# Left-over tokens of two batches in one tile of the gated network's value half

### What does this kernel compute?

```python
def _moe2_ref(x, w_in, w_spatial, b_spatial, w_out):
    h = np.maximum(x @ w_in, 0.0)
    d_ff = h.shape[-1]
    u, v = (h[..., :d_ff // 2], h[..., d_ff // 2:])
    mu = np.mean(v, axis=-1, keepdims=True)
    var = np.mean((v - mu) ** 2, axis=-1, keepdims=True)
    v_n = (v - mu) / np.sqrt(var + 1e-06)
    v_s = np.einsum('ts,bsd->btd', w_spatial, v_n) + b_spatial[None, :, None]
    gated = u * v_s
    return (gated @ w_out).astype(np.float32)
```

### Which lines change?

The left-over tokens of batches 0 and 1, and of 2 and 3, share one tile. `xtail` holds the high parts of both batches' 64 tokens, a new `xtlow` the low parts, and the tile is made with the three matmuls per block of the other tiles, in the value half of the even batch; the odd batch's has none. ScalarE takes the ReLU straight from the two halves of the bank, the even batch's into `vr` and the odd one's into `vtail`, and VectorE no longer adds or takes a maximum. ScalarE and VectorE wait for batch 1's load ahead of the first shared tile. The loops over batches become Python loops, written out in the program of PE, ACT and DVE.

```diff
@@ -204,7 +204,8 @@
         gl = sb(pc, "gl", [P, KD, S], F32R)
         ur = sb(pc, "ur", [P, KD, S], F32)
         vh = sb(pc, "vh", [P, TILES, GF], F32R)
-        pc.enter_context(nc.sbuf_tensor("gap3", [P, 640], F32))
+        xtlow = sb(pc, "xtlow", [P, KD, P], F32R)
+        pc.enter_context(nc.sbuf_tensor("gap3", [P, 128], F32))
         wv = sb(pc, "wv", [P, KD, 2, GF], F32R)
         gt = sb(pc, "gt", [P, 2, HALF], F32)
         vtail = sb(pc, "vtail", [TAIL, GF], F32)
@@ -248,7 +249,7 @@
         w1_in = [sem(f"w1_in{i}") for i in range(4)]
         raw_in = {n: [sem(f"raw_{n}{h}") for h in range(2)] for n in "abcd"}
         u_back = [sem(f"u_back{i}") for i in range(2)]
-        x2_first = [sem(f"x2_first{i}") for i in range(3)]
+        x2_first = [sem(f"x2_first{i}") for i in range(4)]
         x2_in = sem("x2_in")
         u_out = [sem(f"u_out{h}") for h in range(2)]
         r_out = [sem(f"r_out{i}") for i in range(2)]
@@ -268,7 +269,6 @@
 
 
         dve_passed = sem("dve_passed")
-        mvar_set = sem("mvar_set")
         mix_hi = sem("mix_hi")
         mix_ready = sem("mix_ready")
         qk_done = sem("qk_done")
@@ -338,11 +338,9 @@
         x2_split = sem("x2_split")
         v_done = sem("v_done")
         v_relu = sem("v_relu")
-        tail_half = sem("tail_half")
+        tail_relu = sem("tail_relu")
         xtail_hi = sem("xtail_hi")
         xtail_split = sem("xtail_split")
-        tail_sum = sem("tail_sum")
-        tail_relu = sem("tail_relu")
         stats = sem("stats")
         var_ready = sem("var_ready")
         root_done = sem("root_done")
@@ -409,6 +407,19 @@
         def wc_loads(slot):
 
             return wc_total(slot) + 16 * (slot == (n_wc - 1) % SLOTS)
+
+        def v_tiles(b):
+
+            return b * (TILES - 1) + (b + 1) // 2
+
+        def tails(x, b):
+
+            return x.rearrange("p k (e c) -> p k e c", e=2) if b is None else (
+                tok[:].rearrange("p k (e t) -> p k e t", t=S)[:, :, b:b + 2, S - TAIL:S])
+
+        def v_tail(b):
+
+            return vr[0:TAIL, TILES - 1, :] if b % 2 == 0 else vtail[:, :]
 
         block = ctx.enter_context(nc.Block())
 
@@ -689,7 +700,7 @@
             load_x2(0, slice(3, 4), x2_first[2])
             store_x2(G - 1, 22)
             store_x2(G - 1, 21)
-            load_x2(1, slice(0, KD))
+            load_x2(1, slice(0, KD), x2_first[3])
             store_x2(G - 1, 12)
             sp.wait_ge(rk_used, len(ENTRIES))
             load_group(range(WS, n_wc))
@@ -1096,9 +1107,10 @@
                     if isinstance(b, int) and b == 0:
                         act.wait_ge(x2_first[max(k, 1) - 1], 16)
                     act.activation(x2h[:, k, :], tok[:, k, bass.ds(b * S, S)], ACT.Copy).then_inc(x2_hi, 1)
-                    if k == KD - 1:
-                        act.activation(xtail[:, :, 0:TAIL], tok[:, :, bass.ds(b * S + S - TAIL, TAIL)],
-                                       ACT.Copy).then_inc(xtail_hi, 1)
+                    if k == KD - 1 and b % 2 == 0:
+                        if b == 0:
+                            act.wait_ge(x2_first[3], 16)
+                        act.activation(tails(xtail[:], None), tails(tok, b), ACT.Copy).then_inc(xtail_hi, 1)
 
             step(B - 1, 0)
             for slot in range(SLOTS):
@@ -1175,17 +1187,19 @@
             hi_x2(0, [3])
             def relu_v(b):
                 for t in range(TILES - 1):
-                    act.wait_ge(v_done, b * TILES + t + 1)
+                    act.wait_ge(v_done, v_tiles(b) + t + 1)
                     if not (isinstance(b, int) and b == 0):
                         act.wait_ge(vn_split, b * TILES)
                     act.activation(vr[:, t, :], v_ps[t % 2][:, :], ACT.Relu).then_inc(v_relu, 1)
-                act.wait_ge(v_done, (b + 1) * TILES)
-                if not (isinstance(b, int) and b == 0):
-                    act.wait_ge(tail_sum, b)
-                else:
+                if b % 2:
+                    return
+                act.wait_ge(v_done, v_tiles(b) + TILES)
+                if b == 0:
                     for n in x2_out:
                         act.wait_ge(x2_out[n], 16 * G)
-                act.activation(vtail[:, :], v_ps[0][TAIL:P, :], ACT.Copy).then_inc(tail_half, 1)
+                for e in range(2):
+                    act.activation(v_tail(b + e), v_ps[0][e * TAIL:(e + 1) * TAIL, :],
+                                   ACT.Relu).then_inc(tail_relu, 1)
 
             def root_v(b):
                 act.wait_ge(var_ready, b + 1)
@@ -1204,7 +1218,8 @@
                     act.wait_ge(sp_done, b * 2 * KD)
                 for t in ts:
                     act.wait_ge(normed, b * TILES + t + 1)
-                    act.activation(vh[0:rows(t), t, :], vr[0:rows(t), t, :], ACT.Copy).then_inc(vn_hi, 1)
+                    x = vr[:, t, :] if t < TILES - 1 else v_tail(b)
+                    act.activation(vh[0:rows(t), t, :], x, ACT.Copy).then_inc(vn_hi, 1)
 
             def hi_g(b):
                 for n in range(2 * KD):
@@ -1228,8 +1243,8 @@
                 relu_u(0, [t + 2])
                 hi_v(0, [t])
             relu_u(0, range(TILES + 2, 2 * KD))
-            act.wait_ge(x2_in, 16 * (B - 1))
-            with act.Fori(0, B - 1) as b:
+            act.wait_ge(x2_in, 16 * (B - 2))
+            for b in range(B - 1):
                 hi_x2(b + 1)
                 hi_g(b)
                 relu_v(b + 1)
@@ -1532,10 +1547,12 @@
                     dve.wait_ge(x2_hi, b * KD + k + 1)
                     dve.tensor_tensor(x2l[:, k, :], tok[:, k, bass.ds(b * S, S)], x2h[:, k, :],
                                       ALU.subtract).then_inc(x2_split, 1)
-                    if k == KD - 1:
-                        dve.wait_ge(xtail_hi, b + 1)
-                        dve.tensor_tensor(xtail[:, :, TAIL:P], tok[:, :, bass.ds(b * S + S - TAIL, TAIL)],
-                                          xtail[:, :, 0:TAIL], ALU.subtract).then_inc(xtail_split, 1)
+                    if k == KD - 1 and b % 2 == 0:
+                        dve.wait_ge(xtail_hi, b // 2 + 1)
+                        if b == 0:
+                            dve.wait_ge(rk_lo, len(ENTRIES))
+                        dve.tensor_tensor(tails(xtlow[:], None), tails(tok, b), tails(xtail[:], None),
+                                          ALU.subtract).then_inc(xtail_split, 1)
 
             keep_pt(B - 1, 3, 0)
             keep_pt(B - 1, 3, 1)
@@ -1650,14 +1667,8 @@
                     dve.bn_stats(bst[:, t, :], vr[:, t, :]).then_inc(stats, 1)
 
                 r, t = TAIL, TILES - 1
-                dve.wait_ge(tail_half, b + 1)
-                if not (isinstance(b, int) and b == 0):
-                    dve.wait_ge(vn_split, b * TILES)
-                dve.tensor_tensor(vr[0:r, t, :], v_ps[0][0:r, :], vtail[:, :], ALU.add).then_inc(tail_sum, 1)
-                dve.wait_ge(tail_sum, b + 1)
-                dve.tensor_scalar(vr[0:r, t, :], vr[0:r, t, :], 0.0, None, ALU.max).then_inc(tail_relu, 1)
                 dve.wait_ge(tail_relu, b + 1)
-                dve.bn_stats(bst[0:r, t, :], vr[0:r, t, :]).then_inc(stats, 1)
+                dve.bn_stats(bst[0:r, t, :], v_tail(b)).then_inc(stats, 1)
                 for t in range(TILES):
                     r = rows(t)
                     if t == 0:
@@ -1679,7 +1690,8 @@
                 dve.wait_ge(newton, 5 * b + 5)
                 for t in range(TILES):
                     r = rows(t)
-                    dve.tensor_scalar(vr[0:r, t, :], vr[0:r, t, :], mvar[0:r, t, 0:1], rstd[0:r, t:t + 1],
+                    x = vr[:, t, :] if t < TILES - 1 else v_tail(b)
+                    dve.tensor_scalar(x, x, mvar[0:r, t, 0:1], rstd[0:r, t:t + 1],
                                       ALU.subtract, ALU.mult).then_inc(normed, 1)
                 if not (isinstance(b, int) and b == 0):
                     dve.wait_ge(sp_done, b * 2 * KD)
@@ -1689,7 +1701,7 @@
 
                 r, t = TAIL, TILES - 1
                 dve.wait_ge(vn_hi, (b + 1) * TILES)
-                dve.tensor_tensor(vh[r:P, t, :], vr[0:r, t, :], vh[0:r, t, :], ALU.subtract).then_inc(vn_split, 1)
+                dve.tensor_tensor(vh[r:P, t, :], v_tail(b), vh[0:r, t, :], ALU.subtract).then_inc(vn_split, 1)
 
             def gate(b, n):
                 c = slice(n % 2 * HALF, (n % 2 + 1) * HALF)
@@ -1715,11 +1727,11 @@
                     if n >= 1:
                         lo_g(b, n - 1)
 
-            dve.memset(mvar[:, :, :], 1.0).then_inc(mvar_set, 1)
-            dve.wait_ge(mvar_set, 1)
+            dve.memset(mvar[:, :, :], 1.0).then_inc(blank_set, 1)
+            dve.wait_ge(blank_set, 2)
             norm_v(0)
             dve.wait_ge(bsp_in, 16)
-            with dve.Fori(0, B - 1) as b:
+            for b in range(B - 1):
                 gates(b, True)
                 norm_v(b + 1)
             gates(B - 1, False)
@@ -2035,24 +2047,21 @@
                         pe.wait_ge(wv_in, 16 * KD)
```

(23 more changed lines are left out.)

### What did one profiled run look like?

The page is one execution under the profiler, slowest core; times in us unless marked ns, Lnnn a source line. Parts: engine busy times, 40 slices in busy tenths (PEclk is TensorE's granted clock), DMA queues, the critical chain, the costliest instruction groups (busy, mean ns, idle before and its releaser), DMA issues.

```text
span 712.4 us, 12976 instructions
## 1 busy us (share of the span) xinstructions
PE 703.4 (99%) x4624; PEld 658.8 (92%) x4624; DVE 450.3 (63%) x1028; ACT 340.4 (48%) x769; POOL 179.5 (25%) x183
## 2 busy tenths in 40 slices
PE   8999999999999999999999999999999999999998
PEld 5777777799999999999999999999898998998997
DVE  6879787898572373249868967975484354354241
ACT  7978788864452252234453444443342432432422
POOL 2698646510028708740140000000010100100100
PEclk9999999999999999999999999999999999999999
DMA  7679973155449747899275176468800100100101
GB/s 233 186 257 392 364 251 109 34 205 191 180 155 327 270 167 246 299 380 353 73 253 188 46 265 212 160 215 270 322 1 1 68 0 0 66 0 0 66 1 67
DMA packets 72145, 122.46 MB, mean 172 GB/s; under 512 B 4896, under 2 KB 43808, under 8 KB 71584
## 3 DMA queue, kind: packets, MB, share of 16 engines
q1 hardware_dynamic: 72096, 121.82, 49.2%
HBM read 74.29 MB, written 47.51 MB: 171 GB/s over the span
## 4 chain that ended last, share of the span: by engine, by line
PE 93%; DVE 5%; issue 1%; ACT 0%; DVEq 0%
PE bank L1933 8%; PE bank L1934 8%; PE bank L1935 8%; PE bank L1975 5%; PE bank L1977 4%; PE bank L1976 4%; PE bank L1775 4%; PE wide L1792 4%; PE wide L1975 3%; PE wide L1977 3%; PE wide L1976 3%; PE bank L2084 2%; PE bank L2086 2%; PE bank L2085 2%; PE bank L1900 2%; PE bank L1898 2%
## 5 line engine op out<-in xcount | busy, mean ns | idle before, releaser
L1933 PE MATMUL bank<-xs,w1s 128*128 128x384 f32 x336 | 113.0, 336 | 1.4 <-DVE tok L1466 0.8
L1935 PE MATMUL bank<-xs,w1s 128*128 128x384 f32 x336 | 112.3, 334 | 0.0
L1934 PE MATMUL bank<-xs,w1s 128*128 128x384 f32 x336 | 112.3, 334 | 0.0
L1080 ACT ACTIVATE rk<-tok 128x768 fp32r<-128x768 f32 x72 | 60.9, 848 | 72.2 <-PE bank L1977 32.8
L917 POOL TENSOR_TENSOR vl<-vr,vh 128x512 fp32r<-128x512 f32 x8 | 11.2, 1406 | 291.9 <-ACT vh L1207 291.9
L1058 ACT ACTIVATE sums_u<-bank 128x384 f32<-128x384 f32 x72 | 35.4, 491 | 87.6 <-PE bank L1935 86.3
L930 ACT ACTIVATE sc<-sc,mn 128x256 f32<-128x256 f32 (+1 forms) x144 | 67.0, 469 | 13.3 <-DVE mn L1267 13.3
L1975 PE MATMUL bank<-rk,w2q 128*128 128x384 f32 x208 | 70.0, 337 | 0.3 <-DVE rk L1476 0.2
L1976 PE MATMUL bank<-rk,w2q 128*128 128x384 f32 x208 | 69.5, 334 | 0.0
L1977 PE MATMUL bank<-rk,w2q 128*128 128x384 f32 x208 | 69.5, 334 | 0.0
L1933 PEld LDWEIGHTS bank<-xs,w1s 128*128 128x128 f32 x336 | 63.1, 188 | 2.8 <-issue 1.5
(11 more groups left out here) (213 smaller groups left out, 1820.0 us busy)
## 6 DMA issues: line engine op xcount, KB each, us to landing
r_scr<-tok SPq DMA_DIRECT2D x20, 768.0 KB, 3.8
tok<-r_scr SPq DMA_DIRECT2D x15, 768.0 KB, 6.9
w1raw<-w SPq DMA_DIRECT2D x32, 256.0 KB, 3.9
w2q<-w_scr SPq DMA_DIRECT2D x4, 2048.0 KB, 9.6
wc_scr<-wprep SPq DMA_DIRECT2D x12, 512.0 KB, 6.6
w_scr<-tok SPq DMA_DIRECT2D x11, 512.0 KB, 4.1
qkraw<-qk SPq DMA_DIRECT2D x16, 320.0 KB, 4.9
qkraw<-qk SPq DMA_DIRECT2D x16, 288.0 KB, 3.7
```

Of the source, the lines that this page charges most:

```text
L1080: act.activation(rk[:, n % RING, 0], raw(g, RAW_OF[m])[:, 2 * j:2 * j + 2, :], ACT.Relu if m <= 3 else ACT.Copy).then_inc(rk_hi, 1)
L1933: pe.matmul(o, wh, ah, start=(k == 0 and m in FRESH), stop=False, skip_group_check=True)
L1934: pe.matmul(o, wl, ah, start=False, stop=False, skip_group_check=True)
L1935: last = pe.matmul(o, wh, al, start=False, stop=(k == 1), skip_group_check=True)
```

### What were the times without the change?

| what | value |
|---|---|
| median of three executions | 714.74 us (714.14 to 715.98) |
| profiled execution, its own time | 714.18 us |
| its span in the profile | 712.4 us |
| TensorE busy | 703.4 us (99%) |
| VectorE, ScalarE busy | 450.3 us (63%), 340.4 us (48%) |
| first matmul of value half 0 starts | 495.81 us |
| first ReLU of value half 0 starts on ScalarE | 498.77 us |
| mean granted TensorE clock | 0.999 |

### What was expected?

The prediction took TensorE, 99% busy, to bound the kernel: 714.7 us less 1.8 us for eight fewer matmuls at 0.23 us, with the other parts of the change adding nothing, gave 712.9 us, range 711.8 to 714.6.

### Did it help?

The kernel needs nearly the same time, 0.29% less.

| | before | changed |
|---|---|---|
| median | 715.04 us (14 runs, 714.14 to 716.03) | 712.95 us (14 runs, 712.36 to 714.18) |
| ratio, 95% interval | | 0.9971 [0.9964, 0.9978] |
| span of the profiled execution | 712.4 us | 710.7 us |
| TensorE busy, instructions | 703.4 us, 4624 | 701.7 us, 4616 |
| VectorE busy | 450.3 us | 446.2 us |

What follows compares the result with a forecast made beforehand.

Steps and rivals of the forecast that it cites:

- eight matmuls fewer: TensorE's left-over tiles: 24 matmuls of 512 columns instead of 32, all on the path, saving 1.8 us.
- The price of one matmul: TensorE's left-over matmuls of 512 columns: 0.23 us each from start to start, not the row's 389 ns, because they overlap.
- the writing-out: Batch loops written out: should cost nothing and gain nothing, as TensorE shows no gap where its loop turned.
- Batch 0's wait: TensorE's wait ahead of batch 0's spatial product: 0.22 us, kept unchanged.
- leaving out VectorE's addition and maximum: Batch 0's normalisation chain: gains nothing, since ScalarE's square-root table load follows a ReLU that moves with TensorE's stream.
- TensorE's only wait in the gated network: TensorE's matmuls follow each other without idle time there, except 0.22 us ahead of batch 0's spatial product.
- The early load of batch 1's tokens: Ahead of the shared tile: lands about 498.0 us after 8.1 us, 8.7 us before the left-over matmuls; ScalarE and VectorE wait.
- a slightly late first ReLU: ScalarE, standing still for batch 1's tokens: first ReLU delayed a little, with room left; no size given.
- The last store: Delayed a little by the wait for batch 1's tokens, with room left; no size given.
- The way to a slower kernel: Written-out bodies or late load add seven or eight TensorE waits of some 0.5 us: 716.9 us; slower by over 0.3%: 0.10.

### Why was the prediction right, and which of its steps were not?

**The main cause.** The gain is eight matmuls fewer on an engine that has almost no idle time. The sum was 8 x 0.23 = 1.8 us, 712.9 us in all; measured were 712.95 us, and in the traces the stretch from the first matmul of the value half to the last of the kernel went from 212.98 to 211.16 us, 1.82 us less. With four matmuls whose result nobody reads put back in each of batches 1 and 3, and all else of the change kept, the kernel took 714.80 us and that stretch 212.99 us.

**The time came out closer than the steps.** 712.9 us against a measured 712.95 is in part luck. The forecast started from a median of three executions, 714.7 us, where fourteen gave 715.04, and its gain was 1.8 us, where the medians moved by 2.1. The two differences of 0.3 us cancel.

**The price of one matmul.** The prediction took it from start to start, 0.23 us, and not from the row's duration of 389 ns, by which the gain would have been 3.1 us. The traces show 0.227 us. The granted clock is 1.00 there, the level of 2.4 GHz. The Trainium skill ("TensorE: Matmul & The Clock Gate", section "Back-to-back issue gap") gives about 216 ns for 512 columns at that level as the gap of an isolated matmul, and about 131 ns per matmul for a sustained stream of weight loads and matmuls. This trace's stream of fp32r matmuls, each with a weight load of its own, steps 227 ns: 11 ns above the first figure and far from the second. The trace decides.

**The median moved 2.1 us, the traces 1.8.** The difference of 0.27 us lies within the interval of 1.6 to 2.6 us. The kernel before with its batch loops written out and nothing else changed took 714.77 us against 715.05, ratio 0.9995 [0.9986, 1.0004], and its stretch was 212.99 us, against 212.98. So in the stretch the writing-out neither gains nor costs. Both kernels that have written-out loops and the full number of matmuls have medians (714.77 and 714.80 us) 0.25 to 0.28 us below the kernel before, and the changed kernel is 1.82 to 1.85 us below those two. So the 0.27 us may come with the written-out loops, ahead of the stretch. But the interval of each of these two kernels against the kernel before includes no difference, so the cause of the 0.27 us stays open.

**Batch 0's wait: kept as forecast, for another reason.** The prediction said that leaving out VectorE's addition and maximum gains nothing, since ScalarE loads the square root's table right behind a ReLU that follows TensorE's stream. The load did stand there, and VectorE, with less to do, waited longer for the root, 3.03 us for 1.86. Its timeline, before and after:

```profile
513.88 0.19 DVE L1670 RECIPROCAL rs<-root 128x5 f32<-128x5 f32 x1 [1.86 <-ACT root L1192]
```
```profile
514.95 0.19 DVE L1681 RECIPROCAL rs<-root 128x5 f32<-128x5 f32 x1 [3.03 <-ACT root L1206]
```

TensorE's wait stayed too (0.23 us), but the table load was not what set it. With the square root put one ReLU earlier, the reciprocal came 1.6 us earlier and the gap in TensorE's starts stayed at 0.52 us. What set most of it is a ReLU on ScalarE. The spatial product needs the low part of the left-over tile from VectorE, which needs the high-part copy of that tile from ScalarE, and ahead of this copy ScalarE had the ReLU of piece 6 (TensorE makes the u half in eight pieces, 0 to 7), which waits for TensorE. With the copy put ahead of this ReLU, the gap fell to 0.19 us, where 0.13 us is the step without a wait. This ReLU follows TensorE's stream as the one ahead of the table load does, so the forecast of the time came out the same, by luck as far as this step goes; the ReLU that stands last is the one that counts. The rows that told it were in ScalarE's timeline of the kernel before:

```profile
519.97 0.41 ACT L1199 ACTIVATE ur<-bank 128x288 f32<-128x288 f32 x1 [0.65 <-PE bank L1900]
520.28 0.62 ACT L1207 ACTIVATE vh<-vr 64x512 fp32r<-64x512 f32 x1
```

**Not the only wait.** The prediction named batch 0's as TensorE's only wait in the gated network. There is a second of 0.23 us in the last output product, before and after, and it changes nothing in the sum.

**The table load itself** took 1.28 us in the changed kernel, and the square root began 1.30 us after the load did, 0.02 us behind its end (513.41 and 514.71 us), and the ReLU ahead had ended at about 513.39. The Trainium skill ("ScalarE: Activation LUTs", section "What ACT_TABLE_LOAD costs") gives 1283 ns for the load, with which the trace agrees, and 1380 ns of drain besides, which does not show here.

**The early load of batch 1's tokens.** Forecast was a landing at about 498.0 us, from the 8.1 us that this load took in the trace of before; it took 6.3 us, and ScalarE went on at 496.31. The forecast of a slightly late first ReLU was off: relative to the first matmul it was not later at all. The last store was issued 1.4 us later, without effect, as forecast. The way to a slower kernel, seven or eight new waits on TensorE, did not come: no new gap appears.

### What carries over to other kernels?

Where TensorE has almost no idle time, count matmuls and multiply by their step from start to start. Work taken off other engines at the same time was worth nothing here, as no wait of TensorE became shorter by it.

To find what holds a chain, look at its last instruction and at what stands just ahead of that one in its engine's program. Here an unrelated ReLU that waits for the busy engine stood there, and 1.6 us gained earlier in the chain left TensorE's gap as it was.

A tile half full of rows is worth sharing if the partner's data is there in time. Here the load had landed 10.6 us before the shared matmuls (496.31 to 506.89), and the wait for it cost only idle time on engines with room.

### What did the runs show of the hardware that was not expected?

A wait can cost TensorE's stream more than the idle time that the profile gives. Ahead of batch 0's spatial product of the changed kernel the idle time is 0.23 us, but the starts there are 0.52 and then 0.21 us apart (522.29, 522.81, 523.02), where the step of these matmuls of 288 columns is 0.13 us: 0.47 us in all.

Writing out three bodies of a loop on three engines left the stretch at 212.99 us against 212.98, though the instruction queue q8 moved more. The page of the kernel with nothing else changed and that of the changed kernel both list 34 packets and 0.56 MB, where the kernel before has 29 and 0.48:

```profile
q8 instruction: 34, 0.56, 0.3%
```
